# Batch 1's divisions and time folds on GpSimd in place of VectorE, with calls re-ordered

**Profiler page.** One profiled execution on the slowest core, in us unless ns is written; L12 is line 12 of the kernel. 1 busy time (PEld: TensorE's weight loads), 2 busy tenths in 40 slices (PEclk: granted clock), 3 DMA queues, 4 the chain that ended last, 5 costly groups with the idle time before them and its releaser, 6 DMA issues.

```text
span 444.9 us, 6707 instructions
## 1 busy us (share of the span) xinstructions
PE 434.5 (98%) x2519; PEld 405.8 (91%) x2519; DVE 218.4 (49%) x484; ACT 205.8 (46%) x457; POOL 158.3 (36%) x161
## 2 busy tenths in 40 slices
PE   7989999999999999999999999999999999999997
PEld 6677787889999999999999999999999999999996
DVE  3667788967533635865433455465621026611101
ACT  4585965875325534653432541754413235532211
POOL 3046705984212103841410120852413225442120
PEclk9999999999999999999999999999999999999999
DMA  8933401020400000000210000000000000000000
GB/s 259 275 140 102 126 27 50 1 52 2 158 0 19 1 0 18 1 18 0 83 75 19 0 2 0 18 20 3 0 1 19 1 18 0 1 16 2 18 1 32
DMA packets 7851, 17.58 MB, mean 40 GB/s; under 512 B 751, under 2 KB 4079, under 8 KB 7729
## 3 DMA queue, kind: packets, MB, share of 16 engines
q1 hardware_dynamic: 7820, 17.16, 12.1%
HBM read 14.93 MB, written 2.23 MB: 39 GB/s over the span
## 4 chain that ended last, share of the span: by engine, by line
PE 85%; POOL 5%; ACT 2%; issue 2%; DMA 2%; DVE 2%; SPq 0%; POOLq 0%; DVEq 0%; ACTq 0%
PE spatial L1727 50%; PE hidden L1727 18%; PE front L1727 17%; POOL v_lo L436 2%; DMA late<-expand 1%; DMA stage<-wT 1%; POOL u_lo L394 1%; POOL w_lo L380 1%; POOL sq_lo L402 1%; POOL x_lo L424 0%; POOL g_lo L415 0%; DVE stream L1343 0%; DVE stream L1339 0%; ACT expand_r L797 0%; ACT v_hi L755 0%
## 5 line engine op out<-in xcount | busy, mean ns | idle before, releaser
L1727 PE MATMUL spatial<-w_hi,v_hi 128*128 128x352 f32 (+1 forms) x384 | 128.6, 335 | 1.3 <-POOL v_lo L436 1.3
L1727 PE MATMUL spatial<-w_hi,v_lo 128*128 128x352 f32 (+1 forms) x384 | 125.7, 327 | 0.0
L1727 PE MATMUL spatial<-w_lo,v_hi 128*128 128x352 f32 (+1 forms) x384 | 125.6, 327 | 0.0
L415 POOL TENSOR_TENSOR g_lo<-late,g_hi 128x352 fp32r<-128x352 f32 (+1 forms) x47 | 45.4, 971 | 162.1 <-ACT g_hi L767 161.9
L1727 PEld LDWEIGHTS spatial<-w_hi,v_hi 128*128 128x128 f32 x384 | 72.1, 188 | 4.0 <-issue 2.0
L1427 DVE TENSOR_TENSOR late<-spatial,late 128x352 f32<-128x352 f32 (+1 forms) x47 | 25.0, 535 | 102.1 <-PE spatial L1727 64.8
L1727 PEld LDWEIGHTS spatial<-w_lo,v_hi 128*128 128x128 f32 x384 | 72.2, 188 | 1.4
L1727 PEld LDWEIGHTS spatial<-w_hi,v_lo 128*128 128x128 f32 x384 | 72.1, 188 | 0.0
L436 POOL TENSOR_TENSOR v_lo<-vn,v_hi 128x512 fp32r<-128x512 f32 x32 | 42.2, 1326 | 54.2 <-ACT v_hi L755 54.2
L776 ACT ACTIVATE late<-hidden 128x352 f32<-128x352 f32 (+1 forms) x40 | 18.6, 465 | 55.6 <-PE hidden L1727 38.4
L767 ACT ACTIVATE g_hi<-late 128x352 fp32r<-128x352 f32 (+1 forms) x47 | 23.2, 502 | 38.2 <-DVE late L1427 38.2
(11 more groups left out here) (221 smaller groups left out, 873.9 us busy)
## 6 DMA issues: line engine op xcount, KB each, us to landing
stage<-wT SPq DMA_DIRECT2D x8, 544.0 KB, 3.7
v_sb<-vN SPq DMA_DIRECT2D x4, 576.0 KB, 6.2
stream<-qT SPq DMA_DIRECT2D x3, 544.0 KB, 6.8
out<-o_sb SPq DMA_DIRECT2D x8, 176.0 KB, 1.8
ds_sb<-dft_s SPq DMA_DIRECT2D x1, 1164.5 KB
early<-kT SPq DMA_DIRECT2D x2, 576.0 KB, 3.8
out<-o_sb SPq DMA_DIRECT2D x4, 192.0 KB, 1.9
early_next<-kT SPq DMA_DIRECT2D x1, 576.0 KB, 7.4
```

What stands on the lines that cost most here:

```text
L415: pool.tensor_tensor(g_part[1][:, i % 2, 0:tn], gT[:, i % 2, 0:tn], g_part[0][:, i % 2, 0:tn].bitcast(F32), ALU.subtract).then_inc(g_split, 1)
L1727: return nc.tensor.matmul(out, lhsT, rhs, start=start, stop=stop)
```

**Timings so far.**

| | before |
|---|---|
| time, median of 3 (lowest to highest) | 446.66 us (446.57 to 447.36) |
| the profiled execution's own time; its span | 446.73 us; 444.9 us |
| granted TensorE clock | 1.00 of full speed |
| PE busy | 434.5 us (98%), 2519 matmuls |
| PEld busy | 405.8 us (91%) |
| DVE busy | 218.4 us (49%), 484 instructions |
| ACT busy | 205.8 us (46%), 457 instructions |
| POOL busy | 158.3 us (36%), 161 instructions |

**Reference program.**

```python
# 1. attention with feature products; phi(x)[i,j] = (S1 x)[i] * (S2 x)[j], 64 features
num = einsum('bhsf,bhfd->bhsd', phi(q), einsum('bhsf,bhsd->bhfd', phi(k), v))
den = einsum('bhsf,bhf->bhs', phi(q), phi(k).sum(axis=2))[..., None] + 1e-06
x = num / den                                  # heads side by side: (B, S, 128)
# 2. Fourier mixing and a channel MLP
u = x + real(fft(fft(x, axis=1), axis=2))
un = (u - mean(u)) / sqrt(var(u) + 1e-06)
x = u + relu(un @ w_ch1) @ w_ch2               # 128 -> 512 -> 128
# 3. MLP with a spatial gate
h = relu(x @ w_in); u, v = h[..., :512], h[..., 512:]
vn = (v - mean(v)) / sqrt(var(v) + 1e-06)
out = (u * (w_spatial @ vn + b_spatial)) @ w_out   # w_spatial: 1088 x 1088
```

**Change tried.** VectorE still inverts batch 1's denominators, and now counts each up on a new semaphore, `den_inverted`. The three products of numerators with inverted denominators, and the even and the odd fold, are taken out of VectorE's list for batch 1 and stand in GpSimd's list, behind `w_rest_of(3, 2)` and in front of `w_rest_of(4, 0)`, with `x2_rest(0, 0)` between them. Batches 0, 2 and 3 keep theirs on VectorE. Beside that, calls change places in the lists of all four compute engines, over the whole kernel; the calls themselves and the number of matmuls stay. The list of DMA transfers stays as it is.

```diff
+            def divide_next(c):
+
+                t0, tn = CHUNKS[c]
+                x = stream(1)[:, t0:t0 + tn]
+                pool.wait_ge(x_done, NC)
+                pool.wait_ge(num_copied, NC + c + 1)
+                pool.wait_ge(den_inverted, c + 1)
+                pool.tensor_tensor(x, x, early(1).rden[:, c, 0:tn], ALU.mult).then_inc(x_done, 1)
+
+            def fold_next(odd):
+
+                x, all_x = stream(1), early(1).all
+                f_x = (early(1).e_x, early(1).o_x)[odd]
+                pool.wait_ge(x_done, 2 * NC)
+                pool.wait_ge(folded, 2 + odd)
+                pool.memset(all_x[:, 2 * QS * odd + HS + 1:2 * QS * (odd + 1)], 0.0)
+                if odd:
+                    pool.memset(f_x[:, 0:HS + 1:HS], 0.0)
+                else:
+                    pool.tensor_copy(f_x[:, 0:HS + 1:HS], x[:, 0:HS + 1:HS])
+                pool.tensor_tensor(f_x[:, 1:HS], x[:, 1:HS], x[:, S - 1:HS:-1],
+                                   ALU.subtract if odd else ALU.add).then_inc(folded, 1)
...
             w_rest_of(3, 0)
             w_rest_of(3, 1)
-            w_rest_of(3, 2)
             u_rest(0, 1)
             u_rest(0, 2)
+            w_rest_of(3, 2)
+            divide_next(0)
+            divide_next(1)
+            x2_rest(0, 0)
+            divide_next(2)
+            fold_next(0)
+            fold_next(1)
             w_rest_of(4, 0)
             w_rest_of(4, 1)
             w_rest_of(4, 2)
-            x2_rest(0, 0)
+            w_rest_of(5, 0)
             x2_rest(0, 1)
-            w_rest_of(5, 0)
             w_rest_of(5, 1)
             w_rest_of(5, 2)
+            w_rest_of(6, 0)
             v_rest(0, 0)
...
@@ VectorE @@
-                link(invert(early(b).rden[:, c, 0:CHUNKS[c][1]], CHUNKS[c][1]))
+                last = invert(early(b).rden[:, c, 0:CHUNKS[c][1]], CHUNKS[c][1])
+                if aside(b):
+                    last.then_inc(den_inverted, 1)
+                else:
+                    link(last)
...
+            den_invert(1, 0)
-            ab_rest(1, 2)
-            h1_rest(0, 0, 0)
-            h1_rest(0, 0, 1)
-            inverse(0, 0)
             features_q(1, 2, 0)
-            divide(1, 0)
             h1_rest(0, 0, 2)
             h1_rest(0, 0, 3)
+            inverse(0, 0)
             features_q(1, 2, 1)
+            add_mlp(0, 0)
             den_invert(1, 1)
             h1_rest(0, 1, 0)
-            add_mlp(0, 0)
-            divide(1, 1)
             h1_rest(0, 1, 1)
             den_invert(1, 2)
-            divide(1, 2)
             h1_rest(0, 1, 2)
-            fold_even(1)
-            fold_odd(1)
             h1_rest(0, 1, 3)
-            v_stats(0, 0)
             inverse(0, 1)
             add_mlp(0, 1)
+            inverse(0, 2)
             h1_rest(0, 2, 0)
+            v_stats(0, 0)
+            cos_sin(1, 0)
             v_norm(0, 0)
             h1_rest(0, 2, 1)
-            cos_sin(1, 0)
-            inverse(0, 2)
             cos_sin(1, 1)
             residual(1, 0)
             residual(1, 1)
...
@@ TensorE @@
             numden(1, 2)
             variance(0, 2)
+            up(0, 1, 2)
             down(0, 1, 0)
+            up(0, 1, 3)
             down(0, 1, 1)
-            up(0, 1, 2)
-            v_half(0, 0)
-            up(0, 1, 3)
             down(0, 1, 2)
+            down(0, 1, 3)
             up(0, 2, 0)
             dft_over_d(1, 0)
+            v_half(0, 0)
             dft_over_d(1, 1)
             dft_over_d(1, 2)
-            down(0, 1, 3)
             up(0, 2, 1)
             dft_over_s(1, 0, 1)
             dft_over_s(1, 0, 0)
...
```

More of the change, by code:

```diff
@@ L525, in _ @@
             g_rest(1, 0, 3)
+            x2_rest(2, 0)
+            x2_rest(2, 1)
             g_rest(1, 1, 0)
@@ L830, in _ @@
             num_copy(0, 2)
+            keys(1, 0)
             query(1, 0, 0)
             raw_round(0)
-            w1_round()
-            keys(1, 0)
             round_w(0)
             dft_copy(0, 0)
+            keys(1, 1)
             dft_copy(0, 1)
+            dft_copy(0, 2)
+            raw_round(1)
+            round_w(1)
             query(1, 0, 1)
-            dft_copy(0, 2)
-            round_w(1)
             sines_copy(0, 0)
+            sines_copy(0, 1)
+            round_w(2)
+            w1_round()
             ab_round(1, 1)
[L843 to L847, removed]
             round_w(3)
             u_round(0, 0)
+            square(0, 0)
+            query(1, 1, 0)
+            square(0, 1)
+            square(0, 2)
             u_round(0, 1)
-            square(0, 0)
             query(1, 1, 1)
-            square(0, 1)
-            den_copy(1, 0)
[L855 to L860, removed]
+            hidden(0, 0, 0)
+            u_round(0, 2)
+            deviation(0, 0)
+            ab_round(1, 2)
+            hidden(0, 0, 1)
+            den_copy(1, 0)
             query(1, 2, 0)
             num_copy(1, 0)
-            round_w(4)
             hidden(0, 0, 2)
             hidden(0, 0, 3)
+            round_w(4)
             query(1, 2, 1)
@@ L1091, in _ @@
             square(3, 0)
-            g_round(1, 2, 1)
-            u_round(3, 1)
             v_relu_of(2, 0)
-            v_std_of(2, 0)
-            out_copy(1, 1)
-            v_round_of(2, 0)
             v_relu_of(2, 1)
             v_relu_of(2, 2)
+            out_copy(1, 1)
+            v_std_of(2, 0)
+            v_std_of(2, 1)
+            g_round(1, 2, 1)
+            v_round_of(2, 0)
             u_round(3, 2)
+            v_round_of(2, 1)
+            square(3, 1)
+            v_relu_of(2, 3)
@@ L1128, in _ @@
-            v_round_of(2, 5)
-            v_relu_of(2, 7)
+            v_std_of(2, 5)
             hidden(3, 1, 2)
             hidden(3, 1, 3)
+            v_round_of(2, 4)
+            v_round_of(2, 5)
             v_std_of(2, 6)
-            v_round_of(2, 6)
-            v_std_of(2, 7)
-            x2_round(3, 0)
-            hidden(3, 2, 0)
-            v_relu_of(2, 8)
-            hidden(3, 2, 1)
+            hidden(3, 2, 0)
+            v_relu_of(2, 7)
+            hidden(3, 2, 1)
+            v_std_of(2, 7)
@@ L2155, in _ @@
-            spatial(0, 0, 2, 3, 4)
-            down(1, 0, 3)
-            spatial(0, 0, 3, 2, 3)
+            spatial(0, 0, 1, 2, 3)
+            spatial(0, 0, 3, 2, 3)
+            up(1, 1, 1)
+            down(1, 0, 3)
+            spatial(0, 0, 2, 3, 4)
+            up(1, 1, 2)
+            spatial(0, 0, 1, 3, 4)
+            spatial(0, 0, 0, 4, 5)
+            spatial(0, 0, 2, 4, 5)
             v_half(0, 8)
-            spatial(0, 0, 2, 4, 5)
-            up(1, 1, 2)
             spatial(0, 0, 2, 5, 6)
@@ L2279, in _ @@
             variance(2, 0)
-            spatial(0, 2, 2, 4, 8)
-            spatial(0, 2, 3, 1, 2)
+            spatial(0, 2, 2, 4, 5)
             v_half(1, 2)
+            spatial(0, 2, 2, 5, 6)
+            spatial(0, 2, 3, 2, 3)
+            project(0, 2, 0)
+            spatial(0, 2, 2, 6, 8)
+            v_half(1, 3)
             variance(2, 1)
-            spatial(0, 2, 3, 2, 4)
+            spatial(0, 2, 3, 3, 4)
+            project(0, 2, 1)
             spatial(0, 2, 2, 8, 9)
+            spatial(1, 0, 2, 0, 1)
+            spatial(0, 2, 3, 4, 5)
             center_u(2, 2)
-            v_half(1, 3)
-            project(0, 2, 0)
-            spatial(1, 0, 2, 0, 1)
             v_half(1, 4)
-            spatial(0, 2, 3, 4, 8)
-            up(2, 0, 0)
-            spatial(0, 2, 3, 8, 9)
-            project(0, 2, 1)
+            spatial(0, 2, 3, 5, 9)
+            v_half(1, 5)
             variance(2, 2)
             spatial(1, 0, 3, 0, 1)
-            v_half(1, 5)
+            spatial(1, 0, 0, 0, 1)
+            spatial(1, 0, 2, 1, 2)
+            up(2, 0, 0)
             up(2, 0, 1)
+            spatial(1, 0, 1, 0, 1)
+            v_half(1, 6)
+            spatial(1, 0, 2, 2, 3)
             project(0, 2, 2)
-            v_half(1, 6)
-            spatial(1, 0, 1, 0, 1)
-            spatial(1, 0, 2, 1, 3)
-            spatial(1, 0, 0, 0, 1)
+            spatial(1, 0, 3, 1, 3)
+            spatial(1, 0, 1, 1, 2)
             project(0, 2, 3)
+            spatial(1, 0, 0, 1, 2)
+            v_half(1, 7)
+            spatial(1, 0, 0, 2, 3)
             up(2, 0, 2)
-            spatial(1, 0, 3, 1, 2)
+            up(2, 0, 3)
             down(2, 0, 0)
-            spatial(1, 0, 1, 1, 2)
+            spatial(1, 0, 2, 3, 4)
+            spatial(1, 0, 3, 3, 4)
             down(2, 0, 1)
-            spatial(1, 0, 0, 1, 3)
-            v_half(1, 7)
-            spatial(1, 0, 3, 2, 3)
-            up(2, 0, 3)
-            spatial(1, 0, 3, 3, 4)
-            spatial(1, 0, 2, 3, 4)
-            down(2, 0, 2)
-            down(2, 0, 3)
-            spatial(1, 0, 0, 3, 4)
             spatial(1, 0, 1, 2, 3)
@@ L2321, in _ @@
             up(2, 1, 0)
+            down(2, 0, 2)
+            down(2, 0, 3)
             up(2, 1, 1)
+            spatial(1, 0, 2, 4, 5)
```

(196 more changed lines are left out.)

849 lines of the change are left out of this document (390 added, 459 removed).

**Predicted.** The prediction took TensorE to bound the kernel. Its only gain was 0.9 us, half of 1.76 us of TensorE holes, from VectorE's relief; the moved work fits GpSimd's idle time. It forecast 445.8 us, range 444.2 to 447.6 us.

**After the run.** New time over old: 1.0067, so slower.

The changed kernel took 450.14 us (median of 20 executions, 448.19 to 454.36) against 447.31 us (446.55 to 450.32) before: a ratio of 1.0067 with a 95% interval of 1.005 to 1.0085, 0.67% or about 3 us slower. One execution of all those told of here, of 454.08 us with the front order put back, counts as slow and is left out of its ratio.

A forecast was written before the change was run, and what follows sets the result against it.

The forecast's parts named there:

- faster as the likeliest outcome: Whole kernel: faster by over 0.2% got chance 0.46, within 0.2% got 0.29, slower by over 0.2% got 0.25.
- TensorE sets the pace and has no room behind about 100 us: TensorE's list from about 100 us: runs without a gap, 50.00 of 50 us busy between 200 and 250 us.
- the re-ordered calls were taken as free: TensorE's list from about 100 us: re-ordering can hardly win anything; no cost was given for re-ordered calls anywhere.
- Half of TensorE's holes between 55 and 85 us: TensorE at 55 to 60 and 75 to 85 us: half of 1.76 us of holes comes back, 0.9 us.
- the 3.1 us taken off: VectorE, batch 1: loses three divisions of 0.55 us and two folds of 0.72 us, 3.1 us.
- The size of the moved work: GpSimd, batch 1: 1.0 us for a division, 1.5 us for a fold, 6 us in all.
- the chain behind the last inversion: Batch 1's last division and both folds: 4.0 us on GpSimd, against 2.0 us on VectorE.
- GpSimd's idle time: GpSimd's waits of 8.37 and 4.29 us before two calls: 12.7 us idle, into which the moved 6 us fit.
- The strongest way to the other side: Batch 1's Fourier matmuls start 2 us later, TensorE lacks other work, time 448.2 us; slower by over 0.2% had chance 0.25.

**Why the prediction was wrong.**

Forecast were 445.8 us, with a range of 444.2 to 447.6 us, and faster as the likeliest outcome; measured were 450.14 us against 447.31 us before, 0.67% slower (1.005 to 1.0085).

**The main cause is the new order of calls in the first 40 us, not the work moved to GpSimd.** With only that front order put into the kernel before, and no division or fold moved, the ratio was 1.0067 (1.004 to 1.0094), as large as that of the whole change. With the front put back in the changed kernel, and divisions and folds left on GpSimd, it fell to 1.0021 (0.9999 to 1.0042).

**How the front costs time.** Two ways were seen.
- TensorE's clock falls. In either order TensorE has a hole after batch 0's last numerators (1.40 us before, ending at 24.06 us; 1.30 us in the changed kernel, ending at 27.20 us). In the old order the two 512-column matmuls that center the first MLP weight follow the hole; in the new order the 18 key matmuls of 64 columns do. The granted clock was low (0.996 or less over the span) in 13 of 20 executions of the changed kernel, in 8 of 12 with the front order alone, in 5 of 6 with that one call alone moved in the kernel before, and in 5 of 61 of the kernel before. In the profiled execution of the changed kernel the clock was 0.50 between 30 and 33 us; the keys, the centering and the cosine matmuls took 3.61, 2.02 and 2.51 us instead of 2.12, 1.10 and 1.50 us, 3.4 us together. In all three traces of this order from executions with a low clock (the change, the same with its first pair of calls put back, the front order alone) it fell right behind the hole, between 24 and 30 us. The executions of the changed kernel at 0.996 have a median 1.9 us above those at 1.000, and those at 0.992 one 4.2 us above. What exactly in the activity tips it is not settled by these runs.
- The front ends later even at full clock. The six executions of the changed kernel with a clock of 1.000 have a median of 448.50 us, 1.2 us above the median before. With the centering call put back the clock was low less often (2 of 6), yet the ratio was 1.0065; in its trace, at full clock, batch 0's Fourier sum over time started at 31.62 instead of 30.79 us, because a query rest on VectorE and copies behind it had moved back in their lists. With that one call alone moved in the kernel before, the ratio was 1.0053 (1.0034 to 1.0071), and its one execution at full clock was also late, 448.84 us: there TensorE waited 0.96 us for a copy on ScalarE that stands behind the rounding of the centered weight and behind a wait for a transfer.

Of the 2.8 us between the medians, then, about 1.2 us are there at full clock and the rest, by estimate, comes with the clock's fall.

**The steps of the prediction, one by one.**
- That TensorE sets the pace and has no room behind about 100 us was right in the main: between 200 and 250 us it is busy for 49.67 of 50 us.
- The step that failed is that the re-ordered calls were taken as free. The prediction said that they can hardly win anything behind 100 us, and its sum has no term for those of the first 40 us, where TensorE's list, the copies and the rests all changed places and where TensorE is idle for 1.96 us between 20 and 24 us. In place of nothing that term measured 0.67%, about 3 us, with the front order alone; in its profiled execution batch 0's Fourier sum started 3.4 us late.
- Half of TensorE's holes between 55 and 85 us was expected back, 0.9 us, because VectorE would be relieved. That step failed too. With the front put back, the executions at a clock of 1.000 have a median of 447.7 us, against 447.6 us before. TensorE's wait for the rest of v is as long as before, 0.51 against 0.52 us, and comes at 77.36 instead of 76.73 us. In both traces ScalarE rounds v only behind VectorE's last residual addition of batch 1, which ends at 74.5 us before and 75.1 us after and which follows batch 1's Fourier sum: this hole hangs on that chain, which the change did not shorten. VectorE's relief was also smaller than the 3.1 us taken off: between 40 and 120 us its busy time fell from 61.13 to 59.70 us, 1.4 us. (TensorE was busy for 77.06 of these 80 us, against 76.69 us, but it came to the same work later and not earlier, so this is no time won.)
- The size of the moved work was right: divisions were estimated at 1.0 us and took 0.93 to 1.00 us; folds at 1.5 us and took 1.36 and 1.35 us; the chain behind the last inversion at 4.0 us and took 4.1 us. It fits into GpSimd's idle time.
- The strongest way to the other side was named as batch 1's Fourier matmuls starting 2 us late, behind folds on GpSimd. That the time moved that way is luck as far as this reason goes: the chain is real, but it is not the main cause. With the front put back and all else as changed, batch 1's Fourier sum over time started 0.48 us late, 0.40 of which came from the front. With the divisions and folds alone moved, and no other call re-ordered, the chain does cost something: the kernel took 448.87 us, 1.0031 (1.0012 to 1.0051), and the sum started 0.95 us late.

The stretches from 40 to 120 us that the third point rests on (length, PE, PEld, DVE, ACT, POOL, granted clock, DMA share, GB/s), before:

```profile
40.00:120.00 80.00, 76.69 (x410) 66.94 (x409) 61.13 (x136) 54.42 (x115) 46.01 (x45) 1.00 0.18 54
```

and in the changed kernel with the front put back:

```profile
40.00:120.00 80.00, 77.06 (x409) 67.12 (x409) 59.70 (x129) 53.81 (x113) 52.91 (x53) 1.00 0.17 51
```

**What to carry to other kernels.**

When a change moves some work and re-orders calls beside it, price both: the cheap test is each one alone in the old kernel, and here the re-ordering of the first 40 us alone cost as much as the whole change. Re-order all engines' lists together in such a test: with only one engine's list of that stretch, or the two others', put back, the kernel took 463.17 and 458.42 us, as calls then waited for others that stand late in the lists that were not put back. Before calls of a TensorE-bound kernel change places, look at what follows each hole of its list: with short matmuls behind a hole of 1.3 us the clock was low here in 13 of 20 executions, and these took 1.9 to 4.2 us longer, by the medians of their groups, than those at full clock. Look at the granted clock of every execution, not at one profile: a cause that strikes in 13 of 20 executions can be missing from the one trace that one has, or be overstated by it.

**What the hardware showed that was not expected.**

At the start of the changed kernel's profiled execution the first 18 key matmuls took 3.94 us, from 6.50 us on; in the other kept traces, with the keys or the queries first, they took 2.3 to 3.0 us. The next four matmuls, of 384 columns (two together, one and one), took 0.99, 0.52 and 0.52 us, against 0.62, 0.34 and 0.34 us in the kernel before. Yet the clock column reads 1.00 for the stretch from 0 to 10 us in all of them. So the first stretch of the clock column need not show the level at which the matmuls run, and their durations decide; that it was the clock that slowed them is argued from these durations, not shown.

VectorE slowed down beside GpSimd. Its sum of stream and MLP output (352 columns, both inputs in SBUF) took 0.53 us while GpSimd was idle, and 1.45 us in the changed kernel, when GpSimd was folding. Before, on VectorE's timeline:

```profile
65.05 0.53 DVE L1389 TENSOR_TENSOR stream<-stream,early 128x352 f32<-128x352 f32 x1
```

After:

```profile
67.19 1.45 DVE L1421 TENSOR_TENSOR stream<-stream,early 128x352 f32<-128x352 f32 x1
```

GpSimd's odd fold ran from 66.91 to 68.26 us. This is part of why 3.1 us of work taken off VectorE made it only 1.4 us less busy between 40 and 120 us. The Trainium skill, page "SBUF — State Buffer", section "Who interferes with whom", says that a VectorE operation on two tensors in SBUF contends with GpSimd's reads; the trace agrees, with 0.53 against 1.45 us.
